# Transposing the combine weights once for all blocks, with the gates ahead of the last stage

## The chip, the cores and the metric

One core of one Trainium2 chip runs the whole program. The metric is the device time of one execution in microseconds (us); lower is better. The core has TensorE (PE), VectorE (DVE), ScalarE (ACT), GpSimd (POOL) and SyncE (SP), and 16 DMA engines. PE writes to PSUM (eight banks of 512 float32 columns on 128 partitions); DVE and ACT read PSUM and SBUF, POOL works on SBUF.

## The reference

Three layers follow each other on 14336 tokens of width 192.

```python
# 1: softmax over 7 taps per head, causal window, weighted sum of x
x = attention_like(x, softmax(weight_gen))              # (14336, 192)
# 2: soft mixture: 8 experts with 4 slots each = 32 slots
logits = x @ phi                                        # (14336, 32)
d = softmax(logits, axis=0)                             # dispatch, over tokens
slot_in = d.T @ x                                       # (32, 192)
slot_out[e] = relu(slot_in[e] @ w1[e]) @ w2[e]          # 4 slots each
c = softmax(logits, axis=1)                             # combine, over slots
x = c @ slot_out
# 3: top-1 mixture: 8 experts
l = x @ w_gate; e = argmax(l); p = softmax(l)[e]
s = sigmoid(x @ w_output_gate)[e]
out = p * s * (relu(x @ v1[e]) @ v2[e])
```

The kernel never forms the x of layer 3. As x = c @ slot_out, x @ w_gate is c @ (slot_out @ w_gate) and x @ v1[e] is c @ (slot_out @ v1[e]): the "slot weights" slot_out @ v1[e] (32 x 1024) are computed once for an expert. With the data here all tokens choose one expert, so one pass does; a second part of the program, not run here, goes over all eight.

## The kernel before, in words

The tokens lie as 128 partitions x T = 112 columns. Layers 1 and 2 go over C = 14 chunks of J = 8 columns (lines 399 to 542, 683 to 799, 978 to 1152). Then, once, come the slot sums, the slots' two matrix products (up, turn, down, lines 814 to 853) and the row softmax of the combine logits in four quarters (row_jobs, lines 1056 to 1085). The unnormalised weights exp(logit - max) stay in the tile logit, [128, 112, 32].

**The last stage** goes over NBLK = 28 blocks of B = 4 columns, that is 512 tokens, and for each over FC = 8 chunks of 128 hidden units. run_pass on PE (line 918) does for each chunk:

- one hidden matmul (line 898): gs (slot weights, 128 x 128) times cT (combine weights, slots on partitions, 512 tokens), two chunks ahead of its use. ACT takes the relu of it, rounded, to h_hi (line 633), DVE the rounding's remainder to h_lo (line 1278);
- four pairs of matmuls (lines 911 and 913), one for each of the four token columns s, which add up h_hi times both halves of w2s and h_lo times the high half in bank p_y[s].

Matrix operands are in the 32-bit format float32r, which rounds; so values are split into a high and a low half, stacked on partitions. cT has 32 slots four times over: high, low, high, low, against high, high, low, low of gs.

After the eighth chunk ACT scales the low half of each column (y_low, line 623) and, for the fourth column, the high half (y_high, line 627), DVE adds the rest (y_row, line 1281), and SP stores a block (line 358). The order of ACT around the boundary is written out by hand (lines 637 to 653): h_hi of chunk 0, then y_low of columns 0 to 2 of the block before, h_hi of chunk 1, y_low of column 3, y_high. PE's first matmul of a block into p_y[3] waits for y_high (yhi_sb, line 910), into p_y[0 to 2] for DVE's y_row.

**How a block's cT is made.** ACT rounds exp to the high half in c_hl (row_hi, line 496), POOL computes the low half (row_cut, line 443) and copies the block's weights twice side by side to c_tok (copy_block, line 438). In chunk 0 of the block before, PE transposes it in four steps (c_transposes, line 864, matmuls of line 870), ACT evacuates it to cT (cT_evac, line 593). **The gates** of a block are four more matmuls in its chunk 0 (gates, line 884, matmuls of line 889) against gst, slot_out @ w_gate, split as well; DVE then scales them (gl, line 1174), finds the best expert and its weight in twelve small steps, two or three a chunk (lines 1162 to 1223), of which line 1183 (gsh) subtracts the maximum, and two more (c0, c1, lines 1229 to 1243) give coef, by which y_low scales.

block_loop (line 279) writes blocks 0, 1, 26 and 27 out and runs the others two by two in a loop, where counts of semaphores are worked out from a register.

**Ahead of the last stage** the gates of block 0 give the expert (e0i, line 1251); SP reads it and loads that expert's w1e and w2e (load_expert, line 339). keep_warm (line 733) puts matmuls without use on PE where it would wait. sw2b (line 337) is the last large load before.

Of the kernel before, what the change touches and what calls it, by code (L numbers as in the profile page):

```python
# [58 lines left out]
def mixed_experts(nc, x, weight_gen, phi, s_w1, s_w2, w_gate, w_ogate, h_w1, h_w2, out):  # L59
# [6 lines left out]
    NOUT = (NBLK - 1 + B) * 16  # L66
    HL = PB // 2
# [11 lines left out]
    with ctx:  # L79
# [42 lines left out]
        gst = place("gst", [P, 2, 2 * E], F32R)  # L122
        gl = place("gl", [P, B, 2 * E])
# [27 lines left out]
        c_hl, o2 = at("c_hl", r0, [P, T, 2 * M], F32R)  # L151
# [15 lines left out]
        h_sT, o = at("h_sT", o, [P, 2, F])  # L167
        gs, o = at("gs", r2, [P, F], F32R)
        cT, o = at("cT", o, [P, 2, NT], F32R)
        c_tok, o = at("c_tok", o, [P, 2, B, 2, 2 * M])  # L170
        y_lo, o = at("y_lo", o, [P, B, D])
        y_acc, o = at("y_acc", o, [P, B, D])
        y_hi, o = at("y_hi", o, [P, D])
# [7 lines left out]
        y_all, o4 = at("y_all", r3, [P, T * D])  # L181

# [14 lines left out]
        p_cT = bank[6]  # L197

        def sem(name):
# [28 lines left out]
        r_max, r_sub, r_exp, r_sum, r_rec, r_hi, r_lo = (  # L228
            sem(n) for n in ("r_max", "r_sub", "r_exp", "r_sum", "r_rec", "r_hi", "r_lo"))

        gg_ps, gg_hi, gg_lo = sem("gg_ps"), sem("gg_hi"), sem("gg_lo")
        ct_tok, ct_ps, ct_sb = sem("ct_tok"), sem("ct_ps"), sem("ct_sb")
# [46 lines left out]
        def block_loop(eng, step):  # L279

            step(0, 0, True, False)
            step(1, 1, False, False)
            with eng.Fori(2, NBLK - 3, 2) as b:
                step(b, 0, False, False)
                step(b + 1, 1, False, False)
            step(NBLK - 2, 0, False, False)
            step(NBLK - 1, 1, False, True)

# [8 lines left out]
        def _(sp):  # L297
# [52 lines left out]

            sp.wait_ge(e0_int, 1)
# [8 lines left out]
            with sp.Fori(0, NBLK - 1) as b:  # L360
                store(b, 0)
# [7 lines left out]
            with sp.If(mixed > 0):  # L369
                with sp.Fori(0, E) as e:  # L370
                    load_expert(e, e + 1)
                sp.wait_ge(y_sb, (E + 1) * NBLK * B)
                sp.dma_start(out_d[:, :], y_all[:, :]).then_inc(out_done, 16)
                sp.wait_ge(out_done, NOUT + 16)
# [5 lines left out]
        def _(pool):  # L380
# [57 lines left out]
            def copy_block(b, par, n):  # L438
                wait_for(pool, ct_ps, n * NBLK + b - 1)
                nc.gpsimd.tensor_copy(c_tok[:, par], c_hl[:, bass.ds(b * B, B), :].bitcast(F32).unsqueeze(2)  # L440
                                      .broadcast_to([P, B, 2, 2 * M])).then_inc(ct_tok, 1)

            def row_cut(q):

                t = slice(q * TQ, (q + 1) * TQ)
                pool.wait_ge(r_hi, q + 1)
                nc.gpsimd.tensor_tensor(c_hl[:, t, M:2 * M], logit[:, t, :], c_hl[:, t, 0:M].bitcast(F32),
                                        ALU.subtract).then_inc(r_lo, 1)
# [8 lines left out]

            row_cut(0)
            row_cut(1)
            pool.wait_ge(r_lo, 1)  # L460
            pool.wait_ge(ys_ps, 2)
            copy_block(0, 0, 0)
            copy_block(1, 1, 0)
            row_cut(2)
            row_cut(3)
            w2_cut(0)
            pool.wait_ge(r_lo, 4)
            with pool.Fori(2, NBLK - 1, 2) as b:
                copy_block(b, 0, 0)
                copy_block(b + 1, 1, 0)  # L470
            pool.wait_ge(m_flag, 1)
            mixed = pool.value_load(e0i[0:1, 1:2], min_val=0, max_val=1)
            with pool.If(mixed > 0):
                with pool.Fori(0, E) as e:
                    w2_cut(e + 1)
                    with pool.Fori(0, NBLK - 1, 2) as b:
                        copy_block(b, 0, e + 1)
                        copy_block(b + 1, 1, e + 1)
# [5 lines left out]
        def _(act):  # L484
# [11 lines left out]
            def row_hi(q):  # L496

                act.wait_ge(r_exp, q + 1)
                v = slice(q * TQ, (q + 1) * TQ)
                nc.scalar.copy(c_hl[:, v, 0:M], logit[:, v, :]).then_inc(r_hi, 1)  # L500
# [58 lines left out]

            act.wait_ge(siT_ps, 1)  # L560
# [10 lines left out]
            row_hi(0)  # L571
            relu_rows(0, 0)
            row_exp(2)
            relu_rows(0, 1)
            row_hi(1)
# [7 lines left out]
            row_hi(2)  # L583
            row_hi(3)
# [5 lines left out]
            act.wait_ge(gg_ps, 1)  # L590
            nc.scalar.copy(gst[:, :, :].rearrange("p r e -> p (r e)"), p_misc[:, 0:4 * E]).then_inc(gg_hi, 1)

            def cT_evac(b, par, n):
                act.wait_ge(ct_ps, n * NBLK + b + 1)
                nc.scalar.copy(cT[:, par, :], p_cT[:, :]).then_inc(ct_sb, 1)

            def gate_exps(b):
# [3 lines left out]
                nc.scalar.activation(oexp[:, :, :], gl[:, :, E:2 * E], ACT.Exp, scale=-1.0).then_inc(g_ex, 1)  # L601
# [33 lines left out]
            def run_pass(n):  # L635
                def step(b, par, first, last):
                    for fc in range(FC):
# [14 lines left out]
                        if fc == 2 and not last:  # L652
                            cT_evac(b + 1, 1 - par, n)
# [7 lines left out]
            cT_evac(0, 0, 0)  # L661
# [7 lines left out]
            with act.If(mixed > 0):  # L669
                with act.Fori(1, E + 1) as n:  # L670
                    for k in range(NG):
                        w2_high(n, k)
                    cT_evac(0, 0, n)
# [8 lines left out]
        def _(pe):  # L682
# [50 lines left out]
            def keep_warm(n, to=bank[3]):  # L733
# [68 lines left out]
            keep_warm(1)  # L802
# [3 lines left out]
            keep_warm(2)  # L806
# [4 lines left out]
            keep_warm(1)  # L811
# [32 lines left out]
            pe.wait_ge(xT_sb, NB * C)  # L844
            pe.wait_ge(log_sb, C)
            up(0, 0)
            up(0, 1)
            up(1, 0)
            turn(0)
# [4 lines left out]
            keep_warm(1)  # L854
# [7 lines left out]
            keep_warm(2)  # L862

            def c_transposes(b, par, n):

                pe.wait_ge(ct_tok, n * NBLK + b + 1)
                wait_for(pe, ct_sb, n * NBLK + b)
                for s in range(B):
                    v = c_tok[:, par, s].rearrange("p a m -> p (a m)")
                    mm = nc.tensor.transpose(p_cT[:, s * P:(s + 1) * P], v, ident[:, :])  # L870
                mm.then_inc(ct_ps, 1)

            c_transposes(0, 0, 0)
# [4 lines left out]
            for a in range(2):  # L878
                mm = nc.tensor.matmul(p_misc[:, 0:4 * E], so[:, a].rearrange("p r m -> p (r m)"),
                                      wg_sb[:, a:a + 1, :].broadcast_to([DH, 2, 2 * E]), start=(a == 0), stop=(a == 1))  # L880
            mm.then_inc(gg_ps, 1)
            keep_warm(1)

            def gates(b, par):
                pe.wait_ge(ct_sb, b + 1)
                wait_for(pe, g_sb, b)

                for t in range(B):
                    mm = nc.tensor.matmul(p_misc[:, t * 2 * E:(t + 1) * 2 * E], cT[:, par, t * P:(t + 1) * P], gst[:, 0, :],  # L889
                                          start=True, stop=True)  # L890
                mm.then_inc(g_ps, 1)

            def hidden(b, par, fc, n):
                i = (n * NBLK + b) * FC + fc
                if fc == 0:
                    pe.wait_ge(ct_sb, n * NBLK + b + 1)
                wait_for(pe, lo_sb, i - 1)
                nc.tensor.matmul(p_h[fc % 2][:, :], gs[:, fc * P:(fc + 1) * P], cT[:, par, :],  # L898
                                 start=True, stop=True).then_inc(h_ps, 1)

# [17 lines left out]
            def run_pass(n):  # L918
# [7 lines left out]

                slot_weights(0)
                slot_weights(1)
                pe.wait_ge(gs_lo, NG * n + 1)
                hidden(0, 0, 0, n)  # L930
                hidden(0, 0, 1, n)
# [444 lines left out]
```

## Time and profile before

| what | value |
|---|---|
| median of 3 runs | 556.86 us (556.19 to 557.8) |
| profiled execution | 556.78 us |
| its span in the profile | 555.0 us |
| granted TensorE clock, mean | 0.996 of 2.4 GHz |
| share of the span busy: PE, DVE, ACT, POOL | 96%, 80%, 52%, 30% |
| chain that ended last: PE, ACT, DMA, DVE | 92%, 2%, 2%, 1% |
| the 28 blocks of the last stage | from about 219 to 549 us |

An engine is busy while it executes; waiting does not count. The chain that ended last is followed back from the last instruction, at each step to what released it. Matmuls are pipelined, so their durations overlap: the distance between the starts of two matmuls tells more than the duration of one. PEld is PE's loading of weights. A timeline row gives start, duration, engine, line, what is written and read; "x3" are three instructions merged into one row.

### The profile page before, as it was taken

How to read it: one execution, taken by the hardware profiler on the slowest of the kernel's cores; microseconds unless marked ns; L12 is line 12 of the kernel's file. 1: busy time of each engine (PE TensorE's matmuls, PEld its weight loads, DVE VectorE, ACT ScalarE, POOL GpSimd, SP SyncE). 2: the span in 40 equal slices, each digit the busy share in tenths (PEclk: the TensorE clock that was granted, in tenths of full speed). 3: DMA queues.
4: the chain of work that ended last, by engine and by line, in shares of the span. 5: the costliest groups of instructions: out<-in, count | busy, mean ns of one | idle time of the engine just before them, and what ended most of it. 6: DMA issues, size and time to landing. Idle time of an engine off the chain costs nothing.

```text
span 555.0 us, 13116 instructions
## 1 busy us (share of the span) xinstructions
PE 532.7 (96%) x4236; PEld 493.7 (89%) x4236; DVE 441.3 (80%) x956; ACT 290.1 (52%) x670; POOL 168.6 (30%) x105
## 2 busy tenths in 40 slices
PE   2999999999999998999999999999999999999995
PEld 1889998899988467999999999999999999999994
DVE  6789999999998635677788777787777777777875
ACT  2144544445444644555566555666555665555652
POOL 5968788888881243000000000000000000000000
PEclk9999999999999999999999999999999999999998
DMA  7545566765410903000001000001000001000011
GB/s 251 174 174 174 174 205 237 218 203 172 141 76 4 338 4 113 30 30 30 28 28 57 28 28 28 28 28 57 28 28 28 28 38 47 28 28 28 28 57 33
DMA packets 21028, 48.05 MB, mean 87 GB/s; under 512 B 2188, under 2 KB 13708, under 8 KB 19336
## 3 DMA queue, kind: packets, MB, share of 16 engines
q1 hardware_dynamic: 20880, 47.42, 25.4%
q10 hardware_dynamic: 120, 0.28, 0.2%
q8 instruction: 15, 0.25, 0.2%
q14 instruction: 13, 0.11, 0.1%
HBM read 36.68 MB, written 11.01 MB: 86 GB/s over the span
## 4 chain that ended last, share of the span: by engine, by line
PE 92%; ACT 2%; DMA 2%; DVE 1%; issue 1%; ACTq 0%; POOL 0%; SPq 0%; DVEq 0%; POOLq 0%
PE bank L911 30%; PE bank L687 19%; PE bank L913 14%; PE bank L898 10%; PE bank L718 3%; PE bank L729 3%; PE bank L870 3%; PE bank L736 2%; PE bank L889 2%; ACT xcT L507 2%; PE bank L755 1%; PE bank L819 1%; PE bank L840 1%; DMA x_raw<-in_x 1%; DMA w1e<-in_moe_w 1%
## 5 line engine op out<-in xcount | busy, mean ns | idle before, releaser
L911 PE MATMUL bank<-w2s,h_hi 128*128 128x384 f32 x896 | 266.3, 353 | 0.0
L913 PE MATMUL bank<-w2s,h_lo 128*128 128x192 f32 x896 | 224.3, 250 | 0.0
L1278 DVE SCALAR_TENSOR_TENSOR h_lo<-bank,h_hi 128x512 fp32r<-128x512 f32 x224 | 154.9, 692 | 43.6 <-ACT h_hi L633 36.2
L633 ACT ACTIVATE h_hi<-bank 128x512 fp32r<-128x512 f32 x224 | 135.6, 605 | 97.3 <-PE bank L898 94.0
L913 PEld LDWEIGHTS bank<-w2s,h_lo 128*128 128x128 f32 x896 | 170.4, 190 | 9.3
L911 PEld LDWEIGHTS bank<-w2s,h_hi 128*128 128x128 f32 x896 | 169.0, 189 | 0.2
L1012 DVE TENSOR_TENSOR prod<-x_raw,bank 128x1536 f32<-128x1536 f32 x70 | 119.8, 1745 | 1.1 <-DMA x_raw<-in_x 1.0
L687 PE MATMUL bank<-ident,prod 128*128 128x128 f32 x1020 | 118.6, 273 | 0.0
L687 PEld LDWEIGHTS bank<-ident,prod 128*128 128x128 f32 x1020 | 112.0, 141 | 5.5 <-issue 4.5
L440 POOL COPY c_tok<-c_hl 128x512 f32 (+1 forms) x28 | 17.1, 616 | 273.2 <-PE bank L870 266.0
L898 PE MATMUL bank<-cT,gs 128*128 128x512 f32 x224 | 94.5, 423 | 0.1
L417 POOL TENSOR_TENSOR prod<-x_raw,w_pool 128x1536 f32<-128x1536 f32 x28 | 79.3, 2833 | 26.6 <-DVE w_pool L997 19.6
L623 ACT ACTIVATE y_lo<-bank,coef 128x192 f32<-128x192 f32 x112 | 41.5, 425 | 29.6 <-PE bank L913 29.6
L1293 DVE SCALAR_TENSOR_TENSOR y_all<-bank,coef,y_lo 128x192 f32 (+1 forms) x84 | 29.9, 411 | 20.3 <-ACT y_lo L623 20.3
L428 POOL TENSOR_TENSOR prod<-prod 128x1536 f32<-128x1536 f32 x13 | 45.1, 3469 | 1.9
L507 ACT COPY xcT<-bank 128x512 f32<-128x512 f32 x42 | 21.9, 594 | 43.7 <-PE bank L687 43.7
L513 ACT COPY xc<-bank 128x384 f32<-128x384 f32 x56 | 24.1, 484 | 36.3 <-PE bank L718 36.2
L898 PEld LDWEIGHTS bank<-cT,gs 128*128 128x128 f32 x224 | 42.0, 188 | 0.5 <-DVE gs L1261 0.5
L736 PE MATMUL bank<-ident 128*128 128x256 f32 x60 | 17.3, 434 | 10.7 <-DVE prod L1012 10.7
L736 PEld LDWEIGHTS bank<-ident 128*128 128x128 f32 x60 | 12.2, 216 | 13.1 <-issue 11.3
L718 PE MATMUL bank<-ident,xcT 128*128 128x128 f32 x168 | 23.1, 274 | 0.2 <-ACT xc L513 0.2
L718 PEld LDWEIGHTS bank<-ident,xcT 128*128 128x128 f32 x168 | 19.1, 141 | 1.0 <-ACT xc L513 0.5
(131 smaller groups left out, 446.0 us busy)
## 6 DMA issues: line engine op xcount, KB each, us to landing
x_raw<-in_x SPq DMA_DIRECT2D x13, 1344.0 KB, 5.7
out<-y_all SPq DMA_DIRECT2D x27, 384.0 KB, 2.3
sw<-in_moe_w SPq DMA_DIRECT2D x8, 768.0 KB, 8.6
w_raw<-in_weight_gen SPq DMA_DIRECT2D x14, 224.0 KB, 7.9
sw2b<-in_moe_w SPq DMA_DIRECT2D x1, 3072.0 KB, 16.1
sw2a<-in_moe_w SPq DMA_DIRECT2D x2, 768.0 KB, 7.5
sw2b<-in_moe_w SPq DMA_DIRECT2D x1, 1536.0 KB, 8.2
x_raw<-in_x SPq DMA_DIRECT2D x1, 768.0 KB, 5.3
```

The costliest lines, as they stand in the source:

```text
L417: nc.gpsimd.tensor_tensor(prod[:, dst, :].rearrange("p (a g) -> p a g", g=G), xs, ws, ALU.mult).then_inc(pool_tap if k == KV else pool_las ...
L428: nc.gpsimd.tensor_tensor(prod[:, KV + par, :], prod[:, KV + par, :], prod[:, KV + 2, :], ALU.add).then_inc(pool_add, 1)
L623: nc.scalar.mul(y_lo[:, s, :], p_y[s][:, D:2 * D], coef[:, par, s:s + 1]).then_inc(ylo_sb, 1)
L633: nc.scalar.activation(h_hi[:, fc % 4, :], p_h[fc % 2][:, :], ACT.Relu).then_inc(hi_sb, 1)
L687: mm = nc.tensor.matmul(p_conv[n // 4][:, n % 4 * P:(n % 4 + 1) * P], prod[:, src, n * P:(n + 1) * P], ident[:, :], start=(first and n % 4 ...
L718: mm = nc.tensor.transpose(p_back[i % 2][:, r * P:(r + 1) * P], xcT[:, n * P:(n + 1) * P], ident[:, :])
L736: nc.tensor.matmul(to[:, 0:2 * P], ident[:, :], ident[:, :].unsqueeze(1).broadcast_to([P, 2, P]), start=True, stop=True)
L898: nc.tensor.matmul(p_h[fc % 2][:, :], gs[:, fc * P:(fc + 1) * P], cT[:, par, :], start=True, stop=True).then_inc(h_ps, 1)
L911: nc.tensor.matmul(p_y[s][:, 0:2 * D], h_hi[:, fc % 4, s * P:(s + 1) * P], w2s[:, fc, :], start=(fc == 0), stop=False)
L913: mm = nc.tensor.matmul(p_y[s][:, D:2 * D], h_lo[:, fc % 4, s * P:(s + 1) * P], w2s[:, fc, 0:D], start=False, stop=(fc == FC - 1))
L1012: nc.vector.tensor_tensor(prod[:, k, :].rearrange("p (a g) -> p a g", g=G), xs, ws, ALU.mult).then_inc(tap if k < KV - 1 else last_tap, 1)
L1278: nc.vector.scalar_tensor_tensor(h_lo[:, fc % 4, :], p_h[fc % 2][:, :], 0.0, h_hi[:, fc % 4, :].bitcast(F32), ALU.max, ALU.subtract).then_ ...
```

## The change

- The exps of a quarter (7 blocks) are transposed by 7 PE transposes (eT_turn), before any rounding, and evacuated by ACT over the tile logit itself (eT_evac), so that logit becomes eT: [4 columns x 32 slots on partitions, block, 128 tokens]. This is done once, quarters 0 and 1 before the slots' matrix products, 2 and 3 after.
- Gates are then one matmul a block, from eT against bg, slot_out @ w_gate laid out as four diagonal blocks (part is the mask), float32; all 28 run before the last stage. DVE scales a quarter at a time (gate_evac), into gl for all tokens.
- POOL cuts a quarter of eT to high and low halves (cut), and SP spreads them by 16 transfers a quarter (fill: 32 partitions x 7 blocks x 128 tokens, 114,688 B each) to cT, now [4 x 32, 14 blocks, 512]: two quarters, each half used twice. Cut q of 2 and 3 waits until the last hidden matmul that reads the half to be written over has run (h_ps), fill q stands between the stores of SP's queue, and PE waits for it (ct_in) before the quarter's first hidden matmul.
- copy_block, row_cut, row_hi, c_transposes, cT_evac, gst and most keep_warm calls go. hidden reads cT at an address taken from the block's register.
- PE's block loop is written out again, with steps 12, 13 unrolled as well; ACT's and DVE's stay. DVE has eleven gate steps a block in place of twelve, the row sums of quarter 1 come before the maxima of quarter 2.

The core of the diff:

```diff
+        cT, o2 = at("cT", r0, [P, 2 * BQ, NT], F32R)
+        eT = logit[:, :, :].rearrange("p (b t) m -> p b (t m)", t=B)
...
+            def fill(q, n):
+                sp.wait_ge(eT_cut_lo, NQ * n + q + 1)
+                for r in range(4):
+                    src = eT_hi if r % 2 == 0 else eT_lo
+                    for t in range(B):
+                        sp.dma_start(cT[r * M:(r + 1) * M, q % 2 * BQ:(q % 2 + 1) * BQ, t * P:(t + 1) * P].bitcast(F32),
+                                     src[t * M:(t + 1) * M, :, :].bitcast(F32)).then_inc(ct_in[q % 2], 16)
+            fill(0, 0)
             sp.wait_ge(e0_int, 1)
...
-            with sp.Fori(0, NBLK - 1) as b:
+            fill(1, 0)
+            with sp.Fori(0, BQ) as b:
+                store(b, 0)
+            fill(2, 0)
+            with sp.Fori(BQ, 2 * BQ) as b:
+                store(b, 0)
+            fill(3, 0)
+            with sp.Fori(2 * BQ, NBLK - 1) as b:
                 store(b, 0)
...
+            def cut(q, n):
+                pool.wait_ge(eT_sb, 2 * (q + 1))
+                if q > 0:
+                    pool.wait_ge(ct_in[(q - 1) % 2], FILL * (2 * n + (q - 1) // 2 + 1))
+                if q > 1:
+                    pool.wait_ge(h_ps, (n * NBLK + (q - 1) * BQ) * FC)
+                v = eT[:, q * BQ:(q + 1) * BQ, :]
+                nc.gpsimd.tensor_copy(eT_hi[:, :, :], v).then_inc(eT_cut_hi, 1)
+                pool.wait_ge(eT_cut_hi, k + 1)
+                nc.gpsimd.tensor_tensor(eT_lo[:, :, :], v, eT_hi[:, :, :].bitcast(F32), ALU.subtract).then_inc(eT_cut_lo, 1)
+            cut(0, 0)
             w2_cut(0)
+            cut(1, 0)
+            cut(2, 0)
+            cut(3, 0)
...
+            def eT_evac(q):
+                wait_for(act, r_sum, 2 * q + 1)
+                act.wait_ge(eT_ps, q + 1)
+                for i in (0, B):
+                    n = min(B, BQ - i)
+                    nc.scalar.copy(eT[:, q * BQ + i:q * BQ + i + n, :].rearrange("p b x -> p (b x)"),
+                                   bank[2 + 2 * (q % 2) + i // B][:, 0:n * P]).then_inc(eT_sb, 1)
...
-                        if fc == 2 and not last:
-                            cT_evac(b + 1, 1 - par, n)
...
+            def eT_turn(q):
+                pe.wait_ge(r_exp, q + 1)
+                for i in range(BQ):
+                    mm = nc.tensor.transpose(eT_bank(q, i), eT[:, q * BQ + i, :], ident[:, :])
+                mm.then_inc(eT_ps, 1)
...
-            keep_warm(1)
+            eT_turn(0)
...
-            keep_warm(2)
+            eT_turn(1)
...
-            keep_warm(1)
+            eT_turn(2)
...
-            keep_warm(2)
-            c_transposes(0, 0, 0)
+            eT_turn(3)
...
+            def gates(b, to):
+                return nc.tensor.matmul(to, eT[:, b, :], bg[:, :, :].rearrange("p t e -> p (t e)"), start=True, stop=True)
+            def hidden(b, fc, n, late):
                 i = (n * NBLK + b) * FC + fc
                 wait_for(pe, lo_sb, i - 1)
-                nc.tensor.matmul(p_h[fc % 2][:, :], gs[:, fc * P:(fc + 1) * P], cT[:, par, :],
+                at = b - 2 * BQ if late else b
+                nc.tensor.matmul(p_h[fc % 2][:, :], gs[:, fc * P:(fc + 1) * P], cT[:, bass.ds(at, 1), :],
                                  start=True, stop=True).then_inc(h_ps, 1)
...
                     for fc in range(FC):
-                        if fc == 0 and not first and isinstance(n, int):
-                            gates(b, par)
-                        if fc == 0 and not last:
-                            c_transposes(b + 1, 1 - par, n)
...
-            pe.wait_ge(gg_lo, 1)
-            gates(0, 0)
-            keep_warm(3)
+            pe.wait_ge(bg_sb, 1)
+            gates(0, p_misc[:, 0:B * 2 * E]).then_inc(g_ps, 1)
+            for q in range(NQ):
+                pe.wait_ge(eT_sb, 2 * (q + 1))
+                for i in range(1 if q == 0 else 0, BQ):
+                    mm = gates(q * BQ + i, gate_bank(q)[:, i * B * 2 * E:(i + 1) * B * 2 * E])
+                mm.then_inc(g_rest, 1)
             pe.wait_ge(g_oh, 1)
             nc.tensor.matmul(p_misc[:, P:P + E], row0[:, :], ohs[:, 0, :], start=True, stop=True).then_inc(oh0_ps, 1)
-            keep_warm(7)
             run_pass(0)
...
+            nc.vector.tensor_tensor(bg[:, :, :], p_misc[:, 0:2 * E].unsqueeze(1).broadcast_to([P, B, 2 * E]),
+                                    part[:, :].unsqueeze(2).broadcast_to([P, B, 2 * E]), ALU.mult).then_inc(bg_sb, 1)
```

## Rows read from the trace of the kernel before

**Rows 1.** The page, part 1: busy us, share of the span, instructions.
```profile
PE 532.7 (96%) x4236; PEld 493.7 (89%) x4236; DVE 441.3 (80%) x956; ACT 290.1 (52%) x670; POOL 168.6 (30%) x105
```

**Rows 2.** Chain of waits, 300 to 345 us, by line.
```profile
by line: PE bank L911 52.0%; PE bank L913 24.0%; PE bank L898 17.1%; PE bank L870 4.5%; PE bank L889 3.3%
```

**Rows 3.** Timeline of a boundary in the loop: start us, us, engine, line, operation.
```profile
323.17 0.41 PE L898 MATMUL bank<-cT,gs 128*128 128x512 f32 x1
...
323.97 1.05 ACT L623 ACTIVATE y_lo<-bank,coef 128x192 f32<-128x192 f32 x3 [1.03 <-PE bank L913]
...
324.55 1.07 DVE L1293 SCALAR_TENSOR_TENSOR y_all<-bank,coef,y_lo 128x192 f32 x3 [0.80 <-ACT y_lo L623]
...
325.34 0.48 PE L898 MATMUL bank<-cT,gs 128*128 128x512 f32 x1
...
325.68 0.45 ACT L627 ACTIVATE y_hi<-bank,coef 128x192 f32<-128x192 f32 x1
...
326.49 0.36 PE L911 MATMUL bank<-w2s,h_hi 128*128 128x384 f32 x1
...
326.77 0.42 PE L898 MATMUL bank<-cT,gs 128*128 128x512 f32 x1
```

**Rows 4.** Timeline of the last boundary, blocks 26 to 27.
```profile
535.45 0.41 PE L898 MATMUL bank<-cT,gs 128*128 128x512 f32 x1
...
536.17 1.04 ACT L623 ACTIVATE y_lo<-bank,coef 128x192 f32<-128x192 f32 x3 [1.03 <-PE bank L913]
...
536.62 1.06 DVE L1293 SCALAR_TENSOR_TENSOR y_all<-bank,coef,y_lo 128x192 f32<-128x192 f32 x3 [0.76 <-ACT y_lo L623]
...
537.21 0.47 PE L898 MATMUL bank<-cT,gs 128*128 128x512 f32 x1
...
537.88 0.45 ACT L627 ACTIVATE y_hi<-bank,coef 128x192 f32<-128x192 f32 x1
...
538.37 0.19 PEld L911 LDWEIGHTS bank<-w2s,h_hi 128*128 128x128 f32 x1
538.38 0.44 PE L911 MATMUL bank<-w2s,h_hi 128*128 128x384 f32 x1
...
538.75 0.41 PE L898 MATMUL bank<-cT,gs 128*128 128x512 f32 x1
```

**Rows 5.** POOL's instructions (timeline, and a group of the page) and DVE's gsh.
```profile
204.72 4.13 POOL L447 TENSOR_TENSOR c_hl<-logit,c_hl 128x896 fp32r<-128x896 f32 x2
...
208.22 0.68 DVE L1183 TENSOR_TENSOR gsh<-gl,gmax 128x32 f32<-128x32 f32 x1
...
327.82 0.19 DVE L1183 TENSOR_TENSOR gsh<-gl,gmax 128x32 f32<-128x32 f32 x1
...
L440 POOL COPY c_tok<-c_hl 128x512 f32 (+1 forms) x28 | 17.1, 616 | 273.2 <-PE bank L870 266.0
```

**Rows 6.** Chain of waits, 180 to 216 us, pieces in order of time.
```profile
205.47 0.44 PE bank L870 x4
205.90 0.38 PE bank L879 x4
...
207.75 0.24 DVE gl L1174
...
209.38 0.17 DVE e0i L1251
...
210.53 3.78 DMA w1e<-in_moe_w
```

**Rows 7.** Timeline ahead of the last stage, PE and SP.
```profile
185.20 0.70 PE L736 MATMUL bank<-ident 128*128 128x256 f32 x2
...
210.53 0.87 SPq L346 DMA_DIRECT2D w1e<-in_moe_w  x2
```

**Rows 8.** The page, part 6: DMA issues, KB each, us to landing.
```profile
sw2b<-in_moe_w SPq DMA_DIRECT2D x1, 3072.0 KB, 16.1
...
out<-y_all SPq DMA_DIRECT2D x4, 96.0 KB, 1.7
```

More of the change, by code:

```diff
@@ L66, in mixed_experts @@
     NOUT = (NBLK - 1 + B) * 16
+    NQ = 4
+    BQ = NBLK // NQ
+    FILL = 4 * B * 16
     HL = PB // 2
@@ L121, in mixed_experts @@
         so = place("so", [DH, 2, B, M])
-        gst = place("gst", [P, 2, 2 * E], F32R)
-        gl = place("gl", [P, B, 2 * E])
+        bg = place("bg", [P, B, 2 * E])
         gmax = place("gmax", [P, B])
@@ L287, in block_loop, with eT_bank, gate_bank @@
             step(NBLK - 1, 1, False, True)
+        def eT_bank(q, i):
+            return bank[2 + 2 * (q % 2) + i // B][:, i % B * P:(i % B + 1) * P]
+        def gate_bank(q):
+            return bank[(6, 0, 2, 3)[q]]
         def rows_count(blk, fc, s=B - 1):
@@ L474, in _ @@
                 with pool.Fori(0, E) as e:
+                    cut(0, e + 1)
+                    cut(1, e + 1)
                     w2_cut(e + 1)
-                    with pool.Fori(0, NBLK - 1, 2) as b:
-                        copy_block(b, 0, e + 1)
-                        copy_block(b + 1, 1, e + 1)
+                    cut(2, e + 1)
+                    cut(3, e + 1)
             with pool.Else():
@@ L589, in _ @@
                 nc.scalar.copy(so[:, :, :, e * S:(e + 1) * S], so_view(0, e).unsqueeze(2).broadcast_to([DH, 2, B, S])).then_inc(so_sb, 1)
[L590 to L595, printed above, removed]
+            eT_evac(2)
+            eT_evac(3)
             def gate_exps(b):
@@ L810, in _ @@
             mm.then_inc(siT_ps, 1)
-            keep_warm(1)
+            keep_warm(1, bank[0])
             pe.wait_ge(siT_sb, 1)
@@ L929, in run_pass, with step @@
                 pe.wait_ge(gs_lo, NG * n + 1)
-                hidden(0, 0, 0, n)
-                hidden(0, 0, 1, n)
+                hidden(0, 0, n, False)
+                hidden(0, 1, n, False)
+                if isinstance(n, int):
+                    pe.wait_ge(g_sb, NQ + 1)
                 slot_weights(2)
                 slot_weights(3)
-                def step(b, par, first, last):
+                def step(b, par, first, last, late=False, turn=False, quarter=0):
                     for fc in range(FC):
-                        if fc == 0 and not first and isinstance(n, int):
-                            gates(b, par)
-                        if fc == 0 and not last:
-                            c_transposes(b + 1, 1 - par, n)
                         if first and fc % 2 == 0:
@@ L1221, in s10 @@
                     nc.vector.tensor_tensor(ogs[:, tok, :], ohs[:, tok, :], grd[:, :, :], ALU.mult).then_inc(g_og, 1)
-                return [s0, s1, s2, s3, s4, s5, s6, s7, s8, s8b, s9, s10]
+                first = [s0] if isinstance(b, int) and b == 0 else []
+                return first + [s1, s2, s3, s4, s5, s6, s7, s8, s8b, s9, s10]
             def coef_steps(b, par, n):
@@ L1326, in step @@
                             y_row(b - 1, 1 - par, n, B - 1)
-                        for _ in range(0 if fc < 2 else 3 if fc < 4 else 2):
+                        for _ in range(0 if fc < 2 else 3 if fc < 3 else 2):
                             if todo:
```

179 lines of the change are left out of this document (91 added, 88 removed).

## The prediction

> **What bounds the kernel now.** I read the page first, then the chain of waits, then the timeline at a block boundary. On the page TensorE (PE) is busy for 96% of the span [rows 1]. That alone could hide waits, so the chain of waits comes next: between 300 and 345 us every step of it is PE, nothing else, and the two groups that the change takes out of the loop hold 4.5% (the transposes of the weights, L870) and 3.3% (the gate matmuls, L889) of these 45 us, or 0.51 and 0.37 us at each of the four boundaries in them [rows 2]. The timeline shows the same from outside: from hidden matmul 1 of a block's turn to hidden matmul 2 (L898) take 2.17 us where both groups stand between, and 1.76 us at the last boundary, where only the gates do [rows 3, 4]. The transposes so cost PE 0.41 us there, both together about 0.80 us, and there are 26 boundaries with both, blocks 0/1 to 25/26.
>
> That looks like 26 x 0.80 = 20.8 us. But the chain says only what is late now. What is late next stands in the same timeline, on ScalarE (ACT).
>
> **The loop, step by step.** Four rows of a block's output accumulate in four PSUM banks (p_y). The next block's first matmul into bank 3 waits for y_high (yhi_sb), which has read that bank. ACT gets to y_high only after three y_low, one h_hi and the fourth y_low, a run that starts when the old block's last chunk has left PE, so on work that the change doesn't move. In the loop y_high ends at 326.13, 2.96 us after hidden matmul 1 (323.17), and the bank-3 matmul starts at 326.49: a margin of 0.36 us [rows 3]. It is the same within 0.01 us at the 24 boundaries that ACT runs in its loop, 0.44 at the two others. Take 0.80 us of PE's work away, and that matmul would want to start at 325.69. It can't: it must wait for 326.13.
>
> The last boundary shows what then happens, since its transposes are missing already: y_high ends at 538.33, the bank-3 matmul starts at 538.38, and the following hidden matmul is 0.37 us behind it instead of 0.28 [rows 3, 4]. So 0.05 us of answer and 0.09 us of restart. One more thing differs there: it is unrolled code. y_lo starts 0.72 us after hidden matmul 1 in the unrolled code and 0.80 us in the loop, where the count that is waited for comes from a register [rows 3, 4]. I take PE's wait in the loop to answer 0.08 us later as well.
>
> Gain per boundary: margin + 0.28 - (answer + 0.37). In the loop 0.36 + 0.28 - 0.13 - 0.37 = 0.14 us, where PE's code is unrolled (two boundaries at the half) 0.22, and where ACT's is (0/1, 25/26) 0.29. Sum 22 x 0.14 + 2 x 0.22 + 2 x 0.29 = **4.1 us**. At 26/27 nothing is won, and none in block 0, whose first chunk waits for weights. Bounds: 26 x 0.30 = 7.8 us if the restart is hidden and the answer quick, 1 us if an answer costs 0.12 us more.
>
> The Trainium skill (TensorE: Matmul & The Clock Gate, Architectural detail: the array is 16x 32x32, not 1x 128x128) says that PE's queue pulls weight loads ahead of matmuls in flight. At the last boundary the trace doesn't agree: the load starts at 538.37, with its matmul and after y_high [rows 4]. By the rule the restart would be free, and the loop would gain 26 x 0.09 = 2.3 us more.
>
> Other engines in the loop: VectorE (DVE) loses one 0.2 us scaling per block and ACT the copy of cT after h_hi of chunk 2; both lie beside PE and behind y_high, so they give nothing. GpSimd (POOL) loses its copies, off the path too. Stores wait behind fills 1 to 3 on SP's queue (16 issues x 0.43 us, 6.9 us each [rows 7]); nobody waits for a store but the end, and the last fill is three quarters through the loop. The fills have seven blocks, some 80 us, to land, except the first.
>
> **POOL against DVE.** POOL's cuts are new: per quarter a copy of 128x896 and a subtraction of the same size. The nearest rows are L447, two subtractions in 4.13 us (2.07 each), and the copy of 128x512 in 0.62 us, so about 1.05 us for 896 [rows 5]. Cut 0 falls in the slot stage and cut 1 in block 0, where DVE has only h_lo. Cuts 2 and 3 start with the last hidden matmul of blocks 6 and 13 (wait on h_ps), beside DVE's gate steps. gsh (L1183) took 0.68 us while L447 ran and ended with it (208.90 against 208.85), and 0.19 us in the loop [rows 5]: such a step waits for POOL's instruction to end. Followed through: the step before coef waits until the subtraction is over, 0.5 + 1.05 + 2.07 = 3.6 us after that hidden matmul, or 4.3 if POOL in its turn is held a third longer; y_low of the block, due at 3.5, needs coef, and the next block's h_lo stands behind it on DVE. ACT's run to y_high starts 0.5 to 1.2 us late: twice 0.9 = **+1.8 us** (0 to 2.4).
>
> The Trainium skill (SBUF — State Buffer, Who interferes with whom) makes it an exclusive lock for a whole instruction, against DVE operations with two SBUF inputs. The gsh row agrees. If each cut held DVE through both its instructions, the two would cost 2 x 3.1 = 6.2 us; h_lo reads one input from PSUM, so I don't expect it.
>
> **The stage ahead of the loop.** The chain there goes over gates of block 0, the choice of the expert (e0i), SP and the load of w1e, which lands at 214.31 [rows 6]. Four turns of 7 transposes, at 0.11 each 0.8 us [rows 6], replace keep-warm matmuls of nearly the same length on PE: 0.2 us lost before y_s, 0.2 won before L879. ACT's eight copies and DVE's sums lie beside the up and down matmuls. Then the transposes of block 0 (0.44) go, and ACT's gst and cT give way to one DVE product: L879 ends at 206.28 now, the first gl runs at 207.75; afterwards gl is at about 206.8. gsh loses its 0.49 us of waiting, since POOL is idle by then. e0i so comes 1.4 us sooner, and w1e with it. PE has in the meantime 27 gate matmuls of two records; the nearest row is L879, 0.095 us a record [rows 6]: 5.1 us, done at about 212.5 with oh0, just ahead of w1e at 212.9. So **-1.4 us**; at 0.15 us a record it would be +0.6. The clock needs no keep-warm here: PE works until 212.5.
>
> Fill 0: turn 0 takes the place of the keep-warm matmul at 185.20 [rows 7], so ends at 186.1; ACT's two copies take about an estimated 1.1 us (a y_lo of 192 columns goes in 0.35, [rows 3]), POOL's cut some 3.1 to 3.8, until 191. SP issues 16 transfers until 198; sw2b (issued at 179.5, 16.1 us) is out of the way at 195.7 [rows 8]. 1.84 MB at the rate of sw2b (3072 KB in 16.1 us) take 10 us: landed by 206, before w1e is issued. No cost; if late, see below.
>
> **Sum**: -4.1 + 1.8 - 1.4 = -3.7 us on the profiled execution's 556.78 us (span 555.0; the median of the runs is 556.86): **553.1 us**.
>
> **Rivals.**
> A. PE's whole 0.80 us comes out, -20.8 us in the loop, 536.4 us. For it: the chain is PE alone. Against it: the margin of 0.36 us, and the last boundary. Chance 0.08.
> B. Slower: hidden reads cT at an address worked out from the block's register (it was fixed before), 224 times on PE's sequencer. If each costs PE the 0.08 us that a register costs a wait, it is 17.9 us, and the time 571.0 us. It decides from 17 ns a matmul: 224 x 17 ns = 3.8 us eats the gain. Against it: DVE's three y_all rows, with such addresses in the loop, take 1.07 us there and 1.06 unrolled [rows 3, 4], and PE's loop counts hide already. Chance 0.10.
> C. Fill 0 is late. If its 16 transfers went one after another at the 1.7 us of a 96 KB store [rows 8], it would end at 191 + 27 = 218, and w1e stands behind it on the same queue: slot weights at some 219 instead of 214.3, +5 in place of -1.4, 559.5 us. Chance 0.09.
>
> **The numbers.** 0.73 stay with the forecast; 0.3% (1.7 us) is about what a measurement of this kernel can tell from no change. Of the 0.73, 0.56 are faster (below 555.2), 0.15 within, 0.02 slower, as cuts and gate matmuls take their upper bounds. With A faster 0.64; with a little of C same 0.16; with B and C slower 0.20. The range: 556.8 - 7.8 - 1.6 = 547.4 at the low end, and at the high end the bounds alone (1 us won in the loop, +2.4 for the cuts, +0.6 ahead of it) give 558.8; with A and B left out (0.18) it reaches to C, 559.5.
>
> **What would show it.** In the changed profile: no L870 or L889 in the loop; PE's idle time before the bank-3 matmul released by ACT's y_hi, 0.3 to 0.5 us a boundary; block period 11.6 to 11.7 us instead of 11.8; PE's share of the span lower; blocks 6 and 13 longer by about 1 us; slot weights 1.4 us sooner. Wrong if the period falls to 11.0 (A), if the spacing inside a block grows (B), or if the slot weights wait for a fill (C).

## The result, and the profile after

| what | before | after |
|---|---|---|
| median of the runs | 556.53 us (556.17 to 557.8, 4 runs) | 551.12 us (550.36 to 551.57, 4 runs) |
| profiled execution | 556.78 us | 551.34 us |
| its span | 555.0 us | 549.5 us |

The ratio is 0.9901, 95% interval 0.9885 to 0.9917: faster by 1.0%. The forecast of 553.1 us has the right sign, and the time lies in its range; but the gain is 5.4 us and not 3.7, and the loop's term missed by more than the sum did. Some executions of the kernels below show a mean granted clock of 0.989 to 0.992, where the others show 0.994 to 0.998, and take some 2 to 5 us longer, so where a median holds such executions the text goes by the distance in the loop.

The page of the kernel after, part 1 and the chain by engine and line (its first line answers to [rows 1]):

```profile
PE 526.1 (96%) x4064; PEld 475.2 (86%) x4064; DVE 440.3 (80%) x933; ACT 276.9 (50%) x645; POOL 154.1 (28%) x81
...
PE 87%; ACT 4%; DVE 3%; DMA 2%; issue 2%; ACTq 0%; SPq 0%; POOL 0%; DVEq 0%; POOLq 0%
```

PE has 172 matmuls fewer and 6.6 us less of busy time, about what the span lost, yet it is still busy for 96%. The chain has passed 5 points from PE to ACT, DVE, DMA and issue: PE is held up more often than before.

**Where.** The trace splits the 5.5 us of span. From hidden matmul 1 of boundary 0/1 to that of 26/27 it is 306.62 us before (228.83 to 535.45) and 301.55 after (228.19 to 529.74): 5.07 us less. Boundary 0/1 comes 0.64 us sooner, and the rest behind 26/27 takes some 0.2 us more, which was not followed up. -5.07 - 0.64 + 0.2 = -5.5.

**A boundary.** The timeline of the kernel after, a boundary of the loop, block 9 to 10; these lines answer to [rows 3]:

```profile
332.69 0.41 PE L923 MATMUL bank<-cT,gs 128*128 x1
...
333.48 1.04 ACT L656 ACTIVATE y_lo<-bank,coef 128x192 f32<-128x192 f32 x3 [1.01 <-PE bank L942]
...
334.05 0.42 PE L923 MATMUL bank<-cT,gs 128*128 x1
...
335.19 0.45 ACT L660 ACTIVATE y_hi<-bank,coef 128x192 f32<-128x192 f32 x1
...
335.69 0.19 PEld L940 LDWEIGHTS bank<-w2s,h_hi 128*128 128x128 f32 x1 [0.21 <-ACT y_hi L660]
335.69 0.45 PE L940 MATMUL bank<-w2s,h_hi 128*128 128x384 f32 x1
...
336.06 0.42 PE L923 MATMUL bank<-cT,gs 128*128 x1
```

From hidden matmul 1 to hidden matmul 2 (L923) are 1.36 us, the spacing of every other chunk, where 2.17 stood. So all 0.81 us of the two groups are gone from there. But y_high ends where it ended, 2.95 us after hidden matmul 1 (2.96 before); the bank-3 matmul follows it by 0.05 us, and hidden matmul 3 comes at 3.37 instead of 3.60. At 26 of the 27 boundaries the 0.05 us is the same (at 13/14, behind the second cut, the matmul comes 0.21 us after y_high). The waits of this stretch, 214 to 545 us (engine, line, waited for: us in total, times, longest), have the two that now hold PE, of which neither is in the same list of before:

```profile
PEld bank L940 <- DVE y_all L1357: 6.9, 21, 0.4
...
PEld bank L940 <- ACT y_hi L660: 5.8, 26, 0.3
```

All 21 waits for y_all stand before the matmul of column 0, so earlier in the chunk than those for y_high before column 3: y_high is what ends last. Blocks now follow each other by about 11.52 and 11.58 us in turn, before by 11.79. The turn is ACT's: at every second boundary of the loop its y_lo starts 0.71 us after hidden matmul 1, at the others 0.80, where all were 0.80 before.

**The cuts.** Two periods stand out: 12.13 us from boundary 6/7 to 7/8 and 12.29 from 13/14 to 14/15. The timeline of the first, POOL, DVE and ACT:

```profile
295.30 0.93 POOL L486 CAST eT_hi<-logit 128x896 fp32r<-128x896 f32 x1 [71.51 <-PE bank L923]
295.68 0.59 DVE L1280 TENSOR_TENSOR ogs<-ohs,grd 128x32 f32 x1
...
296.20 0.68 DVE L1342 SCALAR_TENSOR_TENSOR h_lo<-bank,h_hi 128x512 fp32r<-128x512 f32 x1
296.31 2.12 POOL L491 TENSOR_TENSOR eT_lo<-logit,eT_hi 128x896 fp32r<-128x896 f32 x1
...
296.80 1.68 DVE L1297 TENSOR_TENSOR gcm<-ogs,oh 128x32 f32<-128x32 f32 x1
...
298.52 0.19 DVE L1303 TENSOR_REDUCE coef<-gcm 128x4 f32<-128x32 f32 x1
...
298.79 1.04 ACT L656 ACTIVATE y_lo<-bank,coef 128x192 f32<-128x192 f32 x3 [1.56 <-PE bank L942]
```

ogs, 0.19 us elsewhere, ends 0.04 us behind POOL's cast; gcm, 0.18 elsewhere, ends 0.05 us behind POOL's subtraction; and y_lo, which needs coef, starts 1.33 us after hidden matmul 1 (297.46), where the same boundary of run 3 below has 0.71. h_lo, with one input in PSUM, ran beside POOL in its usual 0.68 us.

**Ahead of the last stage.** The chain of waits of the kernel after, 203 to 220 us, pieces in order of time (these answer to [rows 6]):

```profile
203.80 0.92 PE bank L835 x7
...
207.15 0.24 DVE gl L1229
...
208.30 0.17 DVE e0i L1311
...
208.48 0.49 SPq L377
208.97 0.44 issue
...
209.89 0.36 SPq L360
...
210.87 5.17 DMA w2e<-in_moe_w
```

The timeline of the same stretch, SP and PE, answers to [rows 7]:

```profile
190.92 4.04 SPq L371 DMA_DIRECT2D cT<-eT_hi  x4
...
201.08 2.58 SPq L371 DMA_DIRECT2D cT<-eT_lo  x4
...
206.72 6.42 PE L916 MATMUL bank<-bg,logit 128*128 128x64 f32 x56
212.98 0.34 PE L1007 MATMUL bank<-ohs,row 128*128 128x8 f32 x2
213.57 1.10 PE L952 MATMUL bank<-w1e,so 96*128 96x256 f32 x4 [0.25 <-DMA w1e<-in_moe_w]
```

gl comes 0.60 us sooner and e0i 1.08 (208.30 against 209.38), since gsh no longer waits for POOL. w1e is issued only 0.64 us sooner: SP needs 1.42 us from the end of e0i to it, 0.98 before. Then the chain no longer goes over w1e but over w2e, issued behind it, which lands at 216.04. The granted clock is 1.00 of 2.4 GHz from 16 to 545 us, so through this stage as well, where most keep_warm calls are gone.

### The profile page after: what moved, and what is told of

It is laid out like the page before. It is cut to its first block, busy times and chain, and to the rows that moved or that the text cites. A ratio compares the mean times of both kernels' runs of the same rounds, so it can differ in the third digit from the quotient of the medians.

```text
span 549.5 us, 12632 instructions
## 1 busy us (share of the span) xinstructions
PE 526.1 (96%) x4064; PEld 475.2 (86%) x4064; DVE 440.3 (80%) x933; ACT 276.9 (50%) x645; POOL 154.1 (28%) x81
## 4 chain that ended last, share of the span: by engine, by line
PE 87%; ACT 4%; DVE 3%; DMA 2%; issue 2%; ACTq 0%; SPq 0%; POOL 0%; DVEq 0%; POOLq 0%
PE bank L940 31%; PE bank L716 20%; PE bank L942 13%; PE bank L923 9%; PE bank L747 3%; PE bank L758 3%; PE bank L765 2%; ACT xcT L546 2%; ACT y_lo L656 2%; PE bank L784 1%; PE bank L859 1%; DVE y_all L1357 1%; PE bank L880 1%; DMA x_raw<-in_x 1%; DMA w2e<-in_moe_w 1%
## 5 line engine op out<-in xcount | busy, mean ns | idle before, releaser
L940 PE MATMUL bank<-w2s,h_hi 128*128 128x384 f32 x896 | 275.1, 361 | 1.4 <-DVE gs L1325 0.2
L923 PE MATMUL bank<-cT,gs 128*128 (+1 forms) x224 | 93.2, 417 | 1.5 <-DVE h_lo L1342 1.5
L486 POOL CAST eT_hi<-logit 128x896 fp32r<-128x896 f32 x4 | 3.7, 933 | 169.1 <-PE bank L923 149.8
L923 PEld LDWEIGHTS bank<-cT,gs 128*128 128x128 f32 x224 | 42.0, 188 | 2.8 <-issue 1.6
L765 PE MATMUL bank<-ident 128*128 128x256 f32 x28 | 9.4, 502 | 10.7 <-DVE prod L1060 10.7
L765 PEld LDWEIGHTS bank<-ident 128*128 128x128 f32 x28 | 7.0, 258 | 12.1 <-issue 10.7
## 6 DMA issues: line engine op xcount, KB each, us to landing
sw2b<-in_moe_w SPq DMA_DIRECT2D x1, 3072.0 KB, 18.9
```

The source lines that it names most:

```text
L940: nc.tensor.matmul(p_y[s][:, 0:2 * D], h_hi[:, fc % 4, s * P:(s + 1) * P], w2s[:, fc, :], start=(fc == 0), stop=False)
```

## The experiments

Ratios are against runs of the kernel before on the same chip; "after" is the changed kernel, and each edit is made on it. The kernel before took 556.53 us beside after and 557.3 to 557.5 us beside the others, so medians of different rows are not quite comparable; the loop is read from one profiled execution each. "The loop" below is the distance from hidden matmul 1 of boundary 0/1 to that of 26/27.

| kernel | median, us | ratio, 95% | loop, us |
|---|---|---|---|
| before | 556.53 | | 306.62 |
| after | 551.12 | 0.9901 [0.9885, 0.9917] | 301.55 |
| four useless matmuls | 551.65 | 0.9906 [0.9886, 0.9927] | 301.31 |
| eight useless matmuls | 558.54 | 1.0045 [1.0022, 1.0067] | 308.25 |
| cuts later | 550.14 | 0.9867 [0.9849, 0.9885] | 300.16 |
| one more bank | 549.35 | 0.9870 [0.9843, 0.9898] | 299.25 |
| two more banks, cuts later | 543.41 | 0.9747 [0.9732, 0.9761] | 293.74 |
| order of the loads | 552.64 | 0.9926 [0.9904, 0.9949] | 301.46 |
| two banks, cuts and loads | 545.80 | 0.9774 [0.9755, 0.9792] | 293.60 |
| two banks, cuts, order of columns | 542.09 | 0.9741 [0.9721, 0.9761] | 291.86 |

**1 and 2. Work put back on PE at the boundary.** Before the rows of chunk 0, in every block but the first (k is 4 in one kernel, 8 in the other; the results go to a bank that nobody reads then):

```diff
+                        if fc == 0 and not first:
+                            for t in range(k):
+                                nc.tensor.matmul(bank[6][:, t * 16:(t + 1) * 16], gs[:, (t % FC) * P:(t % FC + 1) * P],
+                                                 gs[:, 0:16], start=True, stop=True)
```

> The changed kernel with four matmuls of 16 columns without use put on PE in chunk 0 of blocks 1 to 27, where the old gates stood; they took 0.37 to 0.39 us there. Theory (the boundary ends with ACT's y_high, PE stands idle for 0.44 to 0.53 us before it): the bank-3 matmul would be due 2.85 us after hidden matmul 1 and waits until 2.92 to 3.01 anyway; time unchanged, 551.1 us within 0.5. Rival (PE's work sets the end, the change won time because PE has less to do): 27 x 0.39 = +10.5 us, 561.6.

> The same with eight such matmuls, some 0.78 us, about as much as the old gates and transposes together. Theory: the bank-3 matmul is due 1.63 + 0.78 + 0.86 = 3.27 us after hidden matmul 1, past y_high, so the next hidden matmul comes at 3.55 instead of 3.33: +0.22 x 27 = +6 us, 557. Rival (PE's work counts in full): 27 x 0.78 = +21 us, 572.

The timeline of the kernel with four, at a boundary like the one above:

```profile
333.06 0.41 PE L923 MATMUL bank<-cT,gs 128*128 x1
...
334.43 0.53 PE L973 MATMUL bank<-gs 128*128 128x16 f32 x4
...
334.81 0.48 PE L923 MATMUL bank<-cT,gs 128*128 x1
...
335.56 0.45 ACT L660 ACTIVATE y_hi<-bank,coef 128x192 f32<-128x192 f32 x1
...
336.06 0.19 PEld L940 LDWEIGHTS bank<-w2s,h_hi 128*128 128x128 f32 x1 [0.17 <-ACT y_hi L660]
...
336.42 0.42 PE L923 MATMUL bank<-cT,gs 128*128 x1
```

And with eight:

```profile
334.99 0.41 PE L923 MATMUL bank<-cT,gs 128*128 x1
...
336.35 0.98 PE L973 MATMUL bank<-gs 128*128 128x16 f32 x8
...
337.19 0.47 PE L923 MATMUL bank<-cT,gs 128*128 x1
...
337.49 0.45 ACT L660 ACTIVATE y_hi<-bank,coef 128x192 f32<-128x192 f32 x1
...
338.33 0.36 PE L940 MATMUL bank<-w2s,h_hi 128*128 128x384 f32 x1
...
338.61 0.41 PE L923 MATMUL bank<-cT,gs 128*128 x1
```

Four put hidden matmul 2 back by 0.39 us (1.75 for 1.36), and hidden matmul 3 comes 3.36 us after the first, as without them: a load that would cost 27 x 0.39 = 10.5 us costs nothing. Eight put 0.84 us in, a little more than the change took out. y_high still ends at 2.95, but the bank-3 matmul comes 0.39 us behind it, and the block period is 11.83, about the 11.79 of before. The loop is 6.70 us longer than after, near the 6 of the theory and far from the 21 of the rival. So of 0.8 us at a boundary PE feels about 0.28, the rest disappears in the wait for y_high. And as PE's work alone brings the old period back, what ACT, DVE and POOL lost in the loop shows no gain of its own. This is the main result, and it is what the margin of [rows 3] said.

**3. Cuts 2 and 3 two hidden matmuls later**, behind the gate steps:

```diff
-                    pool.wait_ge(h_ps, (n * NBLK + (q - 1) * BQ) * FC)
+                    pool.wait_ge(h_ps, (n * NBLK + (q - 1) * BQ) * FC + 2)
```

> POOL's cuts 2 and 3 wait for two more hidden matmuls (h_ps + 2), so that they run while DVE has y_row and h_lo and no gate step with two SBUF inputs. Theory (the two blocks of 12.13 and 12.29 us are longer because gcm waits 1.5 us for POOL): both fall to 11.5 to 11.6 us, -1.3 us, 549.8. Rival (the two blocks are longer because of the fill's transfers or the turn to another stretch of code): no change, 551.1.

The timeline of this kernel, the same place:

```profile
297.12 0.18 DVE L1297 TENSOR_TENSOR gcm<-ogs,oh 128x32 f32<-128x32 f32 x1
...
298.57 0.94 POOL L486 CAST eT_hi<-logit 128x896 fp32r<-128x896 f32 x1 [74.25 <-PE bank L923]
```

gcm runs ahead of the cast and takes 0.18 us; the two periods are 11.52 and 11.57 us, like their neighbours. The loop is 1.39 us shorter than after: that is the price of the two cuts. It also gives the loop without them, 300.16 us, 6.46 less than before, or 0.25 at each of 26 boundaries.

**4. One more bank.** Column 3 of odd blocks accumulates in bank 6, so PE waits for y_high of the block before the last:

```diff
+            return bank[6] if s == B - 1 and par == 1 else bank[s]
...
-                        wait_for(pe, yhi_sb, n * NBLK + b)
+                        wait_for(pe, yhi_sb, n * NBLK + b - 1)
```

> The fourth column of odd blocks is added up in PSUM bank 6, free since the change, so that PE's matmul no longer waits for the y_high of the block before. Theory (y_high is what holds the boundary): PE goes on to the next limit, y_row of column 2 and h_lo of chunk 1, and hidden matmul 3 comes 3.0 to 3.2 us after matmul 1 instead of 3.29 to 3.37: -4 to -8 us, 543 to 547. Rival (PE itself, or DVE's y_row alone, sets the boundary): no change, 551.1.

The timeline of this kernel, block 9 to 10:

```profile
330.66 0.41 PE L927 MATMUL bank<-cT,gs 128*128 x1
...
333.12 0.69 DVE L1346 SCALAR_TENSOR_TENSOR h_lo<-bank,h_hi 128x512 fp32r<-128x512 f32 x1
...
333.16 0.45 ACT L664 ACTIVATE y_hi<-bank,coef 128x192 f32<-128x192 f32 x1
...
333.52 0.36 PE L944 MATMUL bank<-w2s,h_hi 128*128 128x384 f32 x1
...
333.86 0.50 PE L927 MATMUL bank<-cT,gs 128*128 x1
```

The bank-3 matmul now starts 0.09 us ahead of y_high's end, and hidden matmul 3 comes at 3.12 or 3.20 instead of 3.29 or 3.37. The loop is 2.30 us shorter than after. The profiled execution, at 547.61, is 3.7 us shorter, but 1.2 of these lie ahead of boundary 0/1, where the edit changes nothing (1.1 of them ahead of the matmul of neg_q), and are put down to no cause; the medians differ by 1.8, with two of this kernel's six executions at a granted clock of 0.989. So y_high was the last wait, and the next limit lies 0.17 us ahead of it: it is h_lo of chunk 1, behind whose end hidden matmul 3 now starts by 0.05 us. The period fell by half of that, 0.09 us; from hidden matmul 3 to the next block's hidden matmul 1 it takes 8.29 or 8.32 us, 8.20 before. In this kernel's waits DVE's y_row, which held column 0 for 6.9 us after, still has its 6.9 us.

**5. Two more banks.** Columns 2 and 3 of odd blocks in banks 7 and 6; ACT and DVE read columns 0 and 1, do their half of chunk 1, then read columns 2 and 3; cuts later as in 3:

```diff
+            return bank[9 - s] if s > 1 and par == 1 else bank[s]
...
-                            for s in range(B - 1):
+                            for s in range(2):
                                 y_low(b - 1, 1 - par, n, s)
                         hi_half(b, fc, n)
                         if fc == 1 and not first:
-                            y_low(b - 1, 1 - par, n, B - 1)
+                            for s in range(2, B):
+                                y_low(b - 1, 1 - par, n, s)
```

> Columns 3 and 2 of odd blocks go to banks 6 and 7, so that TensorE no longer waits at a boundary for anything that is read out of these two banks in the same boundary; ScalarE and VectorE read columns 0 and 1 first, then do their half of the next hidden chunk, then read columns 2 and 3. The two later pieces of the gate weights stay off the gate steps as in the run that moved them. Theory (what is left of the stall at a boundary is the read-out of columns 2 and 3): the third hidden matmul of a block comes some 2.95 us after the first instead of 3.29 to 3.37, 0.38 us less at each of 26 boundaries, 9.9 us, and 1.0 us from the two pieces: 551.1 - 10.9 = 540.2 us. Rival (the read-out of columns 0 and 1 and VectorE's low half of the hidden chunk, which now follows two reads instead of three, hold TensorE just as long): the gain stays near that of one bank alone, 0.1 us a boundary: 547.5 us.

543.41 us lies between the two. The loop is 7.81 us shorter than after, of which 1.39 are the cuts and 6.4 the banks, or 0.25 a boundary and not 0.38: hidden matmul 3 comes at 3.03 to 3.12, not at 2.95. The waits of this kernel over the loop name why:

```profile
PEld bank L945 <- DVE y_all L1362: 7.4, 22, 0.4
```

ACT's y_hi is gone from the list, and DVE's read of column 0 has the whole of it: all 22 waits stand before that column's matmul.

**6. The order of the loads**, first halves of w1e and w2e, then second halves:

> Only the order of the four loads of the first expert's weights changes: first halves of both weights, then second halves. Theory (the chain into block 0 runs over the first half of the second weight, which lands at 216.04 us behind the whole first weight): it lands up to 1 us sooner and the first block's rows start some 0.5 us sooner: 550.6 us. Rival (the second half of the first weight, which the hidden matmuls of later chunks read, now lands last and stops them, or VectorE's own work sets the time): no gain or a loss, 551.1 to 552.5 us.

The rival holds. The timeline of this kernel, PE:

```profile
214.25 1.97 PE L951 MATMUL bank<-w1e,so 96*128 96x256 f32 x8 [1.35 <-DMA w1e<-in_moe_w]
216.27 0.73 PE L922 MATMUL bank<-cT,gs 128*128 128x512 f32 x2
217.35 1.96 PE L951 MATMUL bank<-w1e,so 96*128 96x256 f32 x8 [0.35 <-DMA w1e<-in_moe_w]
```

Both halves of w1e now land later than they are wanted, the first waited for 1.35 us instead of 0.25 (0.22 to 0.77 in the seven kernels with this stage and the old order), and boundary 0/1 comes at 229.20 instead of 228.19. Profiled executions reach this stage up to 1 us sooner or later without a cause in the edit, so the distance from the matmul of neg_q, at the end of the chunks, says it better: 45.23 us here, 43.69 to 44.16 in those seven. That w2e stood on the chain did not mean that it could be had sooner for nothing: w1e, only 0.25 us away from holding PE, paid for it.

**7. Runs 5 and 6 together.**

> The two runs before it together: banks 6 and 7, the two pieces later, and the order of the loads. Theory: the two gains lie in different stages and add up: 539.7 us if both came in full, and in any case the sum of the two measured differences within 0.5 us. Rival (the sooner first block meets the same next limit): the time of the run with the banks alone.

No gain over run 5, 545.80 against 543.41 us. The loop is the same within 0.14 us. Ahead of it this profile says nothing on the loads alone, since the clock fell in it, and it reaches boundary 0/1 3.3 us later than run 5:

```profile
214.82 3.75 PE L956 MATMUL bank<-w1e,so 96*128 96x256 f32 x8 [0.90 <-DMA w1e<-in_moe_w]
```

From 214.82 to 221.64 us the granted clock was 0.50 (1.2 GHz), 1.00 on both sides; PE had just waited 0.90 us for w1e, and these eight slot-weight matmuls took 3.75 us, in run 6 1.97. Run 6's profile has a wait of 1.35 us there and no fall, so the wait alone does not decide it. Three of this kernel's five executions have a mean clock of 0.990 to 0.992; the other two, 543.68 and 544.10 us, lie beside run 5's 542.97 to 543.86. So the loads again bring no gain; whether their loss of run 6 adds to the banks in full, these executions don't show.

**8. Order of the columns.** Run 5, and in chunk 0 PE begins with the two columns whose banks alternate:

```diff
+                order = (2, 3, 0, 1) if fc == 0 and not first else range(B)
+                for s in order:
```

> The run with banks 6 and 7 and the later pieces, and one thing more: in the first chunk of a block TensorE writes columns 2 and 3, whose banks alternate, before columns 0 and 1, whose banks do not; in every other chunk the order stays. In the run with banks 6 and 7 column 0's matmul starts 1.77 to 1.85 us after the first hidden matmul of the boundary, 0.06 us behind VectorE's read of that column, where an undisturbed chunk starts its rows 0.3 us sooner. Theory (that read is the last stall of the boundary): rows of columns 2 and 3 start without a wait, columns 0 and 1 find their banks read, and the third hidden matmul comes 2.80 us after the first instead of 2.92 to 3.12; 0.26 us at each of 26 boundaries, 6.8 us: 536.6 us. Rival (VectorE's low half of the hidden chunk, which stands behind the two reads, ends 2.8 us after the first hidden matmul and holds the third one): under 0.1 us a boundary: 541 us or more.

The timeline of this kernel, block 9 to 10:

```profile
331.62 0.41 PE L928 MATMUL bank<-cT,gs 128*128 x1
331.63 0.74 DVE L1363 SCALAR_TENSOR_TENSOR y_all<-bank,coef,y_lo 128x192 f32 x2 [0.70 <-ACT y_lo L660]
331.87 0.33 PE L946 MATMUL bank<-w2s,h_hi 128*128 128x384 f32 x1
...
332.40 0.69 DVE L1348 SCALAR_TENSOR_TENSOR h_lo<-bank,h_hi 128x512 fp32r<-128x512 f32 x1
...
333.15 0.19 PEld L928 LDWEIGHTS bank<-cT,gs 128*128 128x128 f32 x1 [0.23 <-DVE h_lo L1348]
```

Both theories hold in part. The rows start 0.25 us after hidden matmul 2, with no wait, and hidden matmul 3 comes at 2.81 or 2.90, sooner by 0.22 than in run 5. But it now waits for h_lo of chunk 1, and the next two chunks give most of it back: they take 1.46 and 1.42 us instead of 1.37, with h_lo of the chunk, which stands behind the reads of columns 2 and 3 and then the gate steps on DVE, ending only 0.10 and 0.19 us before the hidden matmul that follows. The period falls by 0.07 us only (the loop by 1.88). At 542.09 us it is the fastest kernel here by its median, though its interval overlaps run 5's. A block still takes 11.23 us in the mean against eight chunks of 1.37 us, 10.96.

## Why the prediction was right, and where not

**The mechanism of the loop was right, its size was not** (-4.1 predicted, -6.46 shown by run 3). That most of the 0.80 us would be lost because y_high is late next stands: runs 1, 2 and 4 show it from three sides. The term that failed is "I take PE's wait in the loop to answer 0.08 us later as well". PE answered in 0.05 us in the loop as in the unrolled code: 0.08 us at 22 boundaries, 1.8 us. The rest comes from y_lo, which at half of the boundaries starts 0.08 us sooner than before, about 1 us in all; why it does so only there was not tried. The two make 0.4 more than was missed, and that much goes again inside the blocks of run 3: from hidden matmul 3 to the next hidden matmul 1 they take 8.20 to 8.24 us, always 8.20 before, 0.4 us over the 26. The restart of 0.37 us was sized rightly. That y_row would hold column 0 first, for 6.9 us in all, the prediction left out; that wait ends before the one for y_high and changed nothing in the sum. Of the signs it named, the wait for y_high came out at 0.21 to 0.33 us instead of 0.3 to 0.5, the block period at 11.5 to 11.6 us instead of 11.6 to 11.7, and PE's share stayed at 96%, since its busy time fell with the span.

**The cuts** cost 1.39 us and not 1.8. The way was as described: the step before coef ended with the subtraction, and ACT's run started 0.61 and 0.62 us late against the same boundaries of run 3. The two blocks are 0.6 and 0.7 us longer, where "about 1 us" was forecast. The term took 0.9 a block from a range of 0.5 to 1.2, whose upper end had POOL held a third longer; it was not held: its two instructions took 0.93 and 2.12 us, 1.05 and 2.07 in the term, and the subtraction ended 3.70 us after the start of the hidden matmul that released the cut, against 3.6.

**The stage ahead** was mis-sized: -1.4 predicted, -0.64 measured, and -1.1 of its own, since this execution had reached the unchanged end of the chunks 0.47 us later (the matmul of neg_q at 184.39 against 183.92). From there to boundary 0/1 it took 44.91 us before and 43.80 after, and 43.69 to 44.16 in the six other kernels with this stage unchanged and no fall of the clock. e0i came 1.08 us sooner instead of 1.4. The gate matmuls took 0.115 us a record instead of the 0.095 of [rows 6], so PE was done at 213.3 with oh0, not at 212.5; that hid behind the landing of w1e by 0.25 us. SP lost 0.44 us between two instructions, for which no row names a cause. The upper bound was mis-added: at 0.15 us a record the prediction's own figures put PE's end at 215.5, which is +1.1 us on the 214.36 of before and not +0.6. The fill's issue was mis-sized too, 12.7 us for 16 instead of 6.9 (0.80 each instead of 0.43), at no cost, as SP had 5 us left before e0i. And sw2b was not out of the way at 195.7: it landed 18.9 us after its issue instead of 16.1 (the page, part 6), at about 199, but no wait of PE for it is in the list.

**The sum** missed by 1.8 us, half of its own size: the loop gave 2.4 us more than predicted and the cuts cost 0.4 less, while the stage ahead gave 0.8 less and the end took 0.2 more. That it missed by less than the loop did is luck.

**The rivals.** A (PE's whole 0.80 us) falls with run 1, where half of it costs nothing. It was not far in another sense: banks, cuts and order of columns bring 14.8 of its 20.8 us out of the loop (306.62 to 291.86), once what is waited for is read out in time. B (an address from the register on PE) falls: from hidden matmul 3 to the next block's hidden matmul 1 it takes 8.20 to 8.23 us with it, 8.20 without. C (fill 0 late) falls: PE's first slot weights waited for w1e, 0.25 us, and for no fill.

**Two rules beside the rows.** The Trainium skill (TensorE: Matmul & The Clock Gate, Architectural detail: the array is 16x 32x32, not 1x 128x128) says that weight loads are pulled ahead of matmuls in flight. Where nothing waits the trace agrees: behind hidden matmul 1 at 332.69 the next load starts at 332.71 and its matmul at 332.94. At the wait for y_high the load again starts with its matmul, at 335.69, and the restart was not free; but the profile puts that wait on the load itself, so these rows do not speak against the rule, as the prediction had them do. The Trainium skill (SBUF — State Buffer, Who interferes with whom) says that a VectorE instruction with two SBUF inputs contends with a GpSimd instruction that reads SBUF, under an exclusive lock, and that one with at most one SBUF input, outside the two-port modes, does not: ogs and gcm held to the end of POOL's instruction, and h_lo at 0.68 us beside it, agree.

## What to carry to other kernels

An engine at 96% with a chain all its own can still have little to give: read in the timeline how far behind its work the next releaser stands, and count a removed group only up to that margin. Before freeing an engine, free what it will wait for: here a second bank for two columns, reading out first what is rewritten first, and the later cuts turned a gain of 1.0% into 2.5%. And keep GpSimd's long instructions away from a stretch in which VectorE has steps with two SBUF inputs that others wait for; here, two hidden matmuls later, they cost nothing that shows.

## What was not expected

- In the loop, where the count comes from a register, ACT's y_lo started 0.08 us later than in the unrolled code [rows 3, 4]; PE's wait answered in 0.05 us in the loop and outside.
- After the change ACT's y_lo started at 0.71 and 0.80 us in turn, though every count in that loop comes from the register; before it was 0.80 always. So the register is not shown to be the cause of the 0.08 us. Open.
- A transfer of 112 KB from SBUF to SBUF held SP's queue for 0.65 to 1.01 us, more than the 0.43 us of w1e's two pieces [rows 7], and landed in 2.3 us (the page, part 6).
- The gate matmuls with float32 operands, 64 columns wide, came at 0.115 us a record, where those 32 columns wide of [rows 6] came at 0.095.
